# A gate from ScalarE's Sigmoid instead of exp, add and reciprocal, in a fused attention and expert kernel

**Profiler page.** How to read it: one execution, slowest core, us unless ns; L and a number is a source line. 1 busy time by engine, 2 the same in 40 slices (tenths; PEclk the granted TensorE clock), 3 DMA queues, 4 the chain that set the end, 5 groups by cost and what they waited for, 6 DMA issues and landing times. The chain is left out here.

```text
span 943.4 us, 20169 instructions
## 1 busy us (share of the span) xinstructions
PE 862.1 (91%) x6435; PEld 836.6 (89%) x6435; DVE 640.4 (68%) x1215; ACT 418.6 (44%) x731; POOL 469.8 (50%) x410
## 2 busy tenths in 40 slices
PE   1779999999999999999999999449999999999994
PEld 1669999999999999999999989349999999999894
DVE  4758687877787878887877865626565656565561
ACT  2324444343434443444343444225555656565552
POOL 4345333343433333434333343227777878787772
PEclk9999999999999999999999999769999999999998
DMA  7925312121213222212121000032366011502620
GB/s 193 275 63 160 101 63 75 61 82 55 87 65 99 67 86 65 75 61 75 61 75 61 14 1 15 14 97 74 105 188 186 29 42 42 164 28 81 181 75 0
DMA packets 42293, 78.81 MB, mean 84 GB/s; under 512 B 6483, under 2 KB 26263, under 8 KB 42274
## 3 DMA queue, kind: packets, MB, share of 16 engines
q1 hardware_dynamic: 37762, 68.34, 23.4%
q0 software_dynamic: 4512, 10.24, 4.1%
HBM read 102.07 MB, written 10.49 MB: 119 GB/s over the span
## 5 line engine op out<-in xcount | busy, mean ns | idle before, releaser
L442 POOL TENSOR_TENSOR g_t<-u_t,r_t 128x512 f32<-128x512 f32 x96 | 134.7, 1403 | 274.6 <-ACT u_t L599 257.4
L594 ACT ACTIVATE r_t<-bank,neg 128x512 f32<-128x512 f32 x96 | 65.9, 686 | 241.0 <-PE bank L1118 240.9
L1130 PE MATMUL bank<-wo_h,g_h 128*128 128x320 f32 x384 | 128.6, 335 | 1.1 <-DVE g_l L848 1.1
L1130 PE MATMUL bank<-wo_h,g_l 128*128 128x320 f32 x384 | 119.8, 312 | 0.0
L1130 PE MATMUL bank<-wo_l,g_h 128*128 128x320 f32 x384 | 119.7, 312 | 0.0
L972 DVE SCALAR_TENSOR_TENSOR h_l<-bank,h_h 128x512 fp32r<-128x512 f32 x76 | 52.4, 690 | 98.4 <-ACT h_h L682 98.4
L842 DVE TENSOR_SCALAR u_t<-bank 128x512 f32<-128x512 f32 x96 | 65.5, 682 | 67.1 <-ACT r_t L594 51.1
L1258 PE MATMUL bank<-w_h,h_h 128*128 128x320 f32 x304 | 95.4, 314 | 0.0
L1258 PE MATMUL bank<-w_h,h_l 128*128 128x320 f32 x304 | 93.9, 309 | 0.0
L1258 PE MATMUL bank<-w_l,h_h 128*128 128x320 f32 x304 | 93.9, 309 | 0.0
L959 DVE TENSOR_TENSOR w_l<-raw,w_h 128x1024 fp32r<-128x1024 f32 x38 | 84.8, 2269 | 8.5 <-ACT w_th L666 8.5
(11 more groups left out here) (181 smaller groups left out, 2384.6 us busy)
## 6 DMA issues: line engine op xcount, KB each, us to landing
raw<-in_w SPq DMA_DIRECT2D x19, 1280.0 KB
raw<-in_w SPq DMA_DIRECT2D x19, 1024.0 KB
W<-decays SPq DMA_DIRECT2D x24, 512.0 KB, 4.4
raw<-in_w SPq DMA_DIRECT2D x38, 256.0 KB
kS<-in_ktok SPq DMA_DIRECT2D x24, 256.0 KB
qT<-in_qt SPq DMA_DIRECT2D x48, 80.0 KB
kT<-in_kt SPq DMA_DIRECT2D x48, 80.0 KB
vS<-in_v SPq DMA_DIRECT2D x24, 160.0 KB, 4.4
```

The source lines that it names most:

```text
L442: pool.tensor_tensor(g_t[p % 2][:, :], u_t[p % 2][:, :], r_t[p % 2][:, :], ALU.add).then_inc(sm["g_done"], 1)
L594: act.activation(r_t[p % 2][:, :], bank_h[p % 2][:, :], ACT.Relu, bias=neg1[:, 0:1]).then_inc(sm["r_done"], 1)
L1130: mm = pe.matmul(bank_acc[tt][:, 0:DM], l[p % 4][:, c], r[:, f, :], start=f == 0 and a == 0, stop=f == NT1 - 1 and a == 2)
```

**Timings so far.**

| what | before |
|---|---|
| time, median of 3 | 945.97 us |
| time of the profiled execution's span | 943.4 us |
| TensorE matmuls busy | 862.1 us, 91% |
| VectorE busy | 640.4 us, 68% |
| ScalarE busy | 418.6 us, 44% |
| GpSimd busy | 469.8 us, 50% |
| matmuls busy in 80 to 580 us, dense stage | 493.5 of 500 us |
| mean granted TensorE clock | 0.976 |

**Computes.**

```python
def _attn_ref(q, k, v, i_gate, f_gate, o_gate):
    ...
    for t in range(S):
        ...
        h_tilde = np.einsum('bhde,bhe->bhd', C, qt)
        nq = np.einsum('bhd,bhd->bh', n, qt)[:, :, None]
        denom = np.maximum(np.abs(nq), 1.0)
        o = 1.0 / (1.0 + np.exp(-o_gate[:, :, t]))
        y[:, :, t] = o * h_tilde / denom

def _moe_ref(x, w_in, w_out):
    h = x @ w_in
    g = np.where(h >= 1, h, np.where(h <= -1, 0.0, (h + 1) ** 2 / 4))
    return g @ w_out

def _moe2_ref(x, w_gate, w1, w2):
    logits = x @ w_gate
    expert_idx = np.argmax(logits, axis=1)
    logits_shift = logits - logits.max(-1, keepdims=True)
    probs = np.exp(logits_shift)
    probs /= probs.sum(-1, keepdims=True) + 1e-09
    gate_w = probs[np.arange(N), expert_idx]
    for e in range(E):
        mask = expert_idx == e
        out[mask] = gate_w[mask, None] * (np.maximum(x[mask] @ w1[e], 0.0) @ w2[e])
```

**Patch.** The output gate is one Sigmoid on ScalarE into one of two `sig` tiles; the Copy with bias 1 and VectorE's reciprocal of 128x320 are gone. In the router, the Sigmoid takes the place of the Exp and no longer adds up the row; VectorE makes 1-s, its reciprocal, the product with s, and the sum over the 8 experts: four small operations more in each of 24 turns. The two Exps on the input gates at the start stay. The hunk that renames semaphores is left out.

```diff
--- before.py
+++ after.py
@@ -129,8 +129,7 @@
         kS = [sb1(f"kS{i}", [P, HP, 2, 64]) for i in range(2)]
         vS = [sb1(f"vS{i}", [P, H, D]) for i in range(2)]
         oS = [sb1(f"oS{i}", [P, DM]) for i in range(2)]
-        eS = sb1("eS", [P, DM])
-        sig = sb1("sig", [P, DM])
+        sig = [sb1(f"sig{i}", [P, DM]) for i in range(2)]
         rden = sb1("rden", [P, H])
         W = [sb1(f"W{i}", [P, H, P]) for i in range(2)]
         WS = sb1("WS", [P, H, P])
@@ -151,6 +150,7 @@
         half1 = sb1("half1", [P, 1])
         lg = sb1("lg", [P, E])
         lg_e = sb1("lg_e", [P, E])
+        lg_c = sb1("lg_c", [P, E])
         mx = sb1("mx", [P, 1])
         nmx = sb1("nmx", [P, 1])
         ixf = sb1("ixf", [P, 1])
...
@@ -573,10 +573,8 @@
             def exp_gate(t, k):
                 u = t * 2 + k
                 act.wait_ge(o_in[k], (t + 1) * 16)
-                act.wait_ge(sm["sig_done"], u + 1)
-                act.activation(eS[:, :], oS[k][:, :], ACT.Exp, scale=-1.0).then_inc(sm["exp_done"], 1)
-                act.wait_ge(sm["exp_done"], u + 1)
-                act.activation(eS[:, :], eS[:, :], ACT.Copy, bias=1.0).then_inc(sm["e_ready"], 1)
+                act.wait_ge(sm["sig_used"], u + 1)
+                act.activation(sig[k][:, :], oS[k][:, :], ACT.Sigmoid).then_inc(sm["e_ready"], 1)
 
             def x_high(t, k):
                 u = t * 2 + k
@@ -615,7 +613,7 @@
 
                 n = t * 2 + tt
                 act.wait_ge(sm["nmx_ready"], n + 1)
-                act.activation(lg_e[:, :], lg[:, :], ACT.Exp, bias=nmx[:, 0:1], accum_out=ssum[:, 0:1]).then_inc(sm["ex_ready"], 1)
+                act.activation(lg_e[:, :], lg[:, :], ACT.Sigmoid, bias=nmx[:, 0:1]).then_inc(sm["ex_ready"], 1)
 
             def ahead(t):
                 exp_gate(t, 0)
@@ -718,7 +716,7 @@
             dve.sem_inc(sm["yl_ready"], 1)
             dve.sem_inc(sm["gl_done"], 2)
             dve.sem_inc(sm["xl_ready"], 1)
-            dve.sem_inc(sm["sig_done"], 1)
+            dve.sem_inc(sm["sig_used"], 2)
             dve.sem_inc(sm["int_used"], 1)
             dve.sem_inc(sm["w1_lo"], 1)
             dve.sem_inc(sm["w2_lo"], 1)
@@ -800,20 +798,14 @@
                 dve.tensor_scalar(den[:, :], den[:, :], 1.0, None, ALU.max).then_inc(sm["den_done"], 1)
                 dve.wait_ge(sm["den_done"], u * 2 + 2)
                 dve.reciprocal(rden[:, :], den[:, :]).then_inc(sm["recip_done"], 1)
-                dve.wait_ge(sm["sig_done"], u + 2)
+                dve.wait_ge(sm["e_ready"], u + 3)
                 dve.wait_ge(sm["xp_ready"], u + 1)
                 dve.tensor_tensor(xs[:, :].rearrange("p (h d) -> p h d", h=H), num[:, :, 0:D],
-                                  sig[:, :].rearrange("p (h d) -> p h d", h=H), ALU.mult).then_inc(sm["xs_done"], 1)
-                dve.wait_ge(sm["xs_done"], u + 1)
+                                  sig[k][:, :].rearrange("p (h d) -> p h d", h=H), ALU.mult).then_inc(sm["sig_used"], 1)
+                dve.wait_ge(sm["sig_used"], u + 3)
                 dve.wait_ge(sm["recip_done"], u + 1)
                 dve.tensor_tensor(xs[:, :].rearrange("p (h d) -> p h d", h=H), xs[:, :].rearrange("p (h d) -> p h d", h=H),
                                   rden[:, :].unsqueeze(2).to_broadcast([P, H, D]), ALU.mult).then_inc(sm["x_ready"], 1)
-
-            def sigmoid(t, k):
-
-                u = t * 2 + k
-                dve.wait_ge(sm["e_ready"], u + 3)
-                dve.reciprocal(sig[:, :], eS[:, :]).then_inc(sm["sig_done"], 1)
 
             def new_state(t, k):
 
@@ -850,7 +842,7 @@
             def route_step(n, k, ins):
 
                 ins.then_inc(sm["route_step"], 1)
-                dve.wait_ge(sm["route_step"], n * 10 + k)
+                dve.wait_ge(sm["route_step"], n * 14 + k)
 
             def route_turn(t, tt):
                 n = t * 2 + tt
@@ -878,15 +870,19 @@
                 dve.wait_ge(sm["pair_free"], t + 1)
                 dve.tensor_copy(pair[tt][:, 0:1], cst[:, C_TOK:C_TOK + NU][:, bass.ds(n, 1)]).then_inc(sm["tok_done"], 1)
                 dve.wait_ge(sm["ex_ready"], n + 2)
-                route_step(n, 6, dve.tensor_scalar(ssum[:, :], ssum[:, :], 1e-9, None, ALU.add))
+                route_step(n, 6, dve.tensor_scalar(lg_c[:, :], lg_e[:, :], -1.0, 1.0, ALU.mult, ALU.add))
+                route_step(n, 7, dve.reciprocal(lg_c[:, :], lg_c[:, :]))
+                route_step(n, 8, dve.tensor_tensor(lg_c[:, :], lg_c[:, :], lg_e[:, :], ALU.mult))
+                route_step(n, 9, dve.tensor_reduce(ssum[:, :], lg_c[:, :], AX.X, ALU.add))
+                route_step(n, 10, dve.tensor_scalar(ssum[:, :], ssum[:, :], 1e-9, None, ALU.add))
                 dve.reciprocal(pair[tt][:, 1:2], ssum[:, :]).then_inc(sm["tok_done"], 1)
                 dve.wait_ge(sm["rank_ready"], n + 2)
                 dve.wait_ge(sm["base_ready"], n + 1)
-                route_step(n, 7, dve.tensor_tensor(rk[:, :], bank_r[:, 0:E], base[:, :], ALU.add))
+                route_step(n, 11, dve.tensor_tensor(rk[:, :], bank_r[:, 0:E], base[:, :], ALU.add))
                 dve.tensor_tensor(base[:, :], bank_r[:, E:2 * E], base[:, :], ALU.add).then_inc(sm["base_ready"], 1)
-                route_step(n, 8, dve.tensor_tensor(rko[:, :], rk[:, :], oh[:, :], ALU.mult))
-                route_step(n, 9, dve.tensor_reduce(dst[:, :], rko[:, :], AX.X, ALU.add))
-                route_step(n, 10, dve.tensor_copy(dsti[tt][:, :], dst[:, :]))
+                route_step(n, 12, dve.tensor_tensor(rko[:, :], rk[:, :], oh[:, :], ALU.mult))
+                route_step(n, 13, dve.tensor_reduce(dst[:, :], rko[:, :], AX.X, ALU.add))
+                route_step(n, 14, dve.tensor_copy(dsti[tt][:, :], dst[:, :]))
                 dve.wait_ge(sm["tok_done"], n * 2 + 2)
                 dve.tensor_copy(ixf[:, :], dst[:, :]).then_inc(sm["pair_ready"], 1)
 
@@ -897,14 +893,12 @@
                 weigh(t, 0, 1)
                 scan(t, 1, 0)
                 scan(t, 1, 1)
-                sigmoid(t, 0)
                 lo_dense(0)
                 new_state(t, 0)
                 outputs(t, 0)
                 weigh(t, 1, 0)
                 x_low(t, 0)
                 weigh(t, 1, 1)
-                sigmoid(t, 1)
                 outputs(t, 1)
                 new_state(t, 1)
                 x_low(t, 1)
@@ -928,11 +922,9 @@
                             scan(t + 1, k, 0)
                             weigh(t + 1, k, 0)
                             scan(t + 1, k, 1)
-                        elif q == 1:
-                            sigmoid(t + 1, k)
                         elif q == 2:
                             outputs(t + 1, k)
-                        else:
+                        elif q == 3:
                             new_state(t + 1, k)
                             if k == 0 and not prev:
                                 lo_dense(1)
```

More of the change, by code:

```diff
@@ L198, in build @@
             "acc2_ready base_ready bias_set c_ready cb_ready const_in dc_ready den_done e_ready eb_ready ex_ready "
-            "exp_done fill0 g_done gate_dve gate_exp gate_lf gate_pe gate_step gate_tr gates_in gh_done "
+            "fill0 g_done gate_dve gate_exp gate_lf gate_pe gate_step gate_tr gates_in gh_done "
             "gl_done h2_ready h_ready hh_done hl_done idx_ready idxs_ready int_ready int_used l2_done lg_ready "
@@ L202, in build @@
             "pool_passed pool_set prefill prep qk_zero r_done rank_ready raw1_in raw2_in recip_done route_step "
-            "row_ready s_done s_ready scan_done sig_done tab_T tab_in tok_done u_done vp_half vp_ready vpp_ready "
+            "row_ready s_done s_ready scan_done sig_used tab_T tab_in tok_done u_done vp_half vp_ready vpp_ready "
             "w1_hi w1_lo w1_tlo w2_hi w2_lo w2_lo_b wg_in wi_cv wi_in wi_lo wo_cv wo_in wo_lo ws_done x2_ready "
-            "x2t_done x2t_ready x_ready xh_ready xl_ready xp_ready xs_done y_ready yh_ready yl_ready zrow "
+            "x2t_done x2t_ready x_ready xh_ready xl_ready xp_ready y_ready yh_ready yl_ready zrow "
         ).split()
```

**Predicted.** The prediction took TensorE to bound the dense stage, busy 493.5 of 500 us. Its terms, -2.5 (dense waits), -0.7 (first block) and +1.6 (last routing), gave -1.6 us, or 944.3 us, range 941.2 to 947.0.

**Effect.** Slower: a run takes 1.8% more time than it did.

The changed kernel takes 961.92 us (median of 4 runs, 959.90 to 966.32) against 945.83 us for the kernel before (median of 4, 943.95 to 948.08): a ratio of 1.0185, 95% interval 1.015 to 1.022. It is 16 us slower. The profiled execution's span is 960.0 us, against 943.4.

What follows compares the result with a forecast made beforehand.

Steps and rivals of the forecast that it cites:

- the added operations in the routing turns inside the dense stage are hidden: Dense stage, where TensorE sets the pace: the four added operations in 22 of the routing turns cost nothing.
- The gain from the lighter gate: Dense stage, TensorE's waits: all 2.4 us for attention outputs, little of 3.9 for the dense copy; 2 to 3 back.
- The start: First block's attention: only 0.7 of the removed reciprocal's 2.13 us come back, since the new state also needs state matmuls.
- The last routing: Two serial turns with TensorE idle, each with four more dependent operations at 0.2 us: 1.6 us added.
- The second table load: ScalarE, at the start: a load for the Sigmoid falls once, in idle time at 10 us before the weights arrive.
- the way to a much slower kernel through reloads in the loop: Dense stage: Sigmoid's tables lack Square or Relu, reloads in each of 96 steps make ScalarE the bound; about 1150 us.

**Why the prediction was wrong.**

I had forecast 944.3 us, 1.6 us less than before. The kernel takes 961.92 us, 16 us more.

**The step that failed: the added operations in the routing turns inside the dense stage are hidden.** I had put the cost of the four new operations in 22 of the 24 routing turns at nothing, on the ground that TensorE sets the pace there, without measuring what room they had. They are not hidden. The change puts four operations of 8 columns or less, 0.2 us each, ahead of the update of `base`, the routing's running count, in VectorE's queue, and TensorE's next transposes must not overwrite the bank before that update has read it. TensorE waits 0.84 us for it in each of the ten blocks after the first, 8.4 us, where no such wait was recorded before. That is the main cause. Three runs show it. With the new gate kept and the four operations left out (the router's weight is then not the reference's), the kernel took 939.5 us, 22.4 less than with both. With all of the changed kernel's operations kept and the update of `base` put ahead of the router's weight, it took 947.4 us, 14.5 less. And with four like operations added to the kernel before, gate untouched, it took 966.3 us, 21.3 more than the 945.0 of the kernel before.

**How the 22.4 us divide.** 14.5 us hang on the operations' place ahead of `base` (the run that moved `base` also moves the add of 1e-9 and the reciprocal of the sum behind it), and the other 7.9 us come from their being there at all: 2.4 us in the last routing, most of the rest as idle time and longer matmuls in the dense stage. In the traces, against the run without the four operations, the ten blocks are 18.2 us longer, the last block 3.5 and the last routing and list 2.0. Of the 18.2, 15.1 are idle time: 8.4 in the waits for `base`, 1.8 in waits for the product of scores and decays, and the rest, 4.9, in waits for the dense copy. The other 3.0 are longer matmuls. Why the waits for the dense copy grow, in the run that moved `base` as well, is open.

The changed kernel's trace has the granted clock at 0.50 (1.2 GHz) four times between 62 and 600 us, for 3.4 us each, against two in the kernel before. Before the fall at 322 us TensorE had waited 0.84 us at 314. But with the four operations left out the clock also fell twice in the ten blocks, and TensorE had no recorded wait there ahead of either fall, so that a wait brings a fall is not shown. What all 18 short falls in the ten blocks of the six traces have in common is that they begin about a microsecond behind a run of 24 narrow attention matmuls.

**How it could have been seen.** The forecast took the absence of a wait in the list for slack. In the kernel before, the transpose started 0.14 or 0.15 us after `base` had ended, in all ten blocks, and TensorE's weight load there had idle time of 0.17 us put down to "issue". The wait was of almost zero length because TensorE's own work ended at the same moment. A constant short distance from a producer's end to its consumer's start is a handover, and here what was put ahead of the producer was paid in full: 0.45 us a block for two operations, 0.84 for four. With `base` early, the same transpose started 0.07 us sooner after the scores, so the kernel before was already waiting by that much.

**The gain from the lighter gate** was put at 2 to 3 us in TensorE's waits: all of the wait for the attention outputs, little of the wait for the dense copy. That was too small. With the gate alone the ten blocks took 449.0 us instead of 453.6, the matmul idle time fell from 5.9 to 1.7 us, and the recorded waits there for the attention outputs (2.4 us) and the dense copy (1.4 us) both went to none. The whole gate was worth 5.5 us in the medians (2.8 to 7.4). The direction and the mechanism were right; I expected little back of the second wait, and in these blocks all of it came. Its longest single case, 2.5 us at the start of the last block, stayed at 2.1. In the changed kernel most of this is lost under the new wait.

**The start** was put at -0.7 us: of the removed reciprocal's 2.13 us in the first block's attention, what was left before the new state would wait for TensorE's state matmuls. The first dense matmul starts 1.72 us earlier, 55.94 instead of 57.66. Of that, 1.07 us were there before the removed reciprocal would have run (the second product with the decays `W` starts at 27.00 instead of 28.07), so the reciprocal's own share is 0.65, as forecast.
The new state waits for TensorE now, as predicted: it starts at 34.91, and the matmuls end at 34.86. The other 1.07 us come with earlier transfers (the first scan of `W` waits for its transfer and starts at 21.27 instead of 22.55 us); all three kernels with the new gate had that product at 26.9 to 27.3 us, all three with the old one at 27.8 to 28.1. Why is open.

**The last routing** was put at +1.6 us, eight operations of 0.2 us with TensorE idle. From the last copy to the list it is +1.0, and +2.0 against the run without the four operations (22.69 and 20.68). The four operations of the last turn start 0.19 to 0.24 us apart, as assumed in the sum. What was missed is the last block ahead of it, +3.5 us, which holds a wait for `base` of 1.3 us and longer waits for the low halves of g (2.3 instead of 1.1 us).

**The second table load** fell where forecast, once, in ScalarE's free time, and the way to a much slower kernel through reloads in the loop did not come about (its 1150 us was given without a working, and no run tests it):

```profile
9.95 1.28 ACT L577 ACT_TABLE_LOAD   x1
11.24 0.47 ACT L577 ACTIVATE sig<-oS 128x320 f32<-128x320 f32 x1
```

The Trainium skill, "ScalarE: Activation LUTs", section "Table sets: the hidden batching unit", has exp and sigmoid in different sets and the cheap functions in every set; the trace agrees, with one load for each and none in the loop.

**What to carry to other kernels.**

Before you add even 0.2 us of work to an engine that is busy for two thirds of the time, look up what that engine releases behind the place, and measure the distance from the release to the start of its consumer in several blocks. A constant 0.15 us is a zero-length wait, which no list of waits shows, and there the operation is on the path. If operations must be added, put them behind the release: here the same 96 cost 22.4 us ahead of it and 7.9 us behind it, where two older operations had been moved behind it with them.

**What the runs showed that I had not expected.**

- Half the dose cost three quarters of the time: two added operations 16.0 us (11.5 to 19.5), four 21.3 (16.8 to 24.7). With two, only 4.5 of the 12.4 us in the ten blocks are the recorded wait for `base`.
- The two parts of the change add up: the gate alone -5.5 us, four like operations alone +21.3 us, together 15.8; the changed kernel measured 16.1 us above the kernel before. They agree more closely than the intervals, several us wide, let one expect.
- VectorE's busy time said nothing: the run that moved `base` had 621.1 us of it and the changed kernel 613.5, and the run with more of it took 14.5 us less.
